# First round of a softmax-weighted window sum fed to a gated MLP: products transposed and added up by TensorE, GpSimd on the second half

## The edit

In the first round VectorE alone forms the seven products of the first half, each over all four tokens (768 elements per partition), and adds nothing. TensorE transposes each product and adds it up in PSUM: eight transposes for each of two groups of 64 rows per tap, into four banks. GpSimd does the second half alone, as soon as the rest of x has landed. The loads are reordered: first the halo, then the first half of x, then the first weights, then the rest of x. The two weight matrices are split into high and low in four parts of four tiles, on ScalarE and VectorE, between the duos of the first round. That round is taken out of the loop on TensorE, ScalarE and VectorE. TensorE runs 16 pairs of matmuls on the identity before the products are there, and the fill of duo 0 starts its passes as their inputs come and ends before duo 1's begins.

```diff
@@ -31,12 +31,16 @@
 
 ATTN_STEPS = 2 * K - 2
-SPLIT = 3
+TAP_BUFS = 5
+WARM_PAIRS = 16
 TILES = FF // P
 
+
 EARLY = 4
-TILES_OF = [slice(0, EARLY), slice(EARLY, TILES)]
-COLS_OF = [slice(0, EARLY * P), slice(EARLY * P, FF)]
+GROUPS = TILES // EARLY
+TILES_OF = [slice(g * EARLY, (g + 1) * EARLY) for g in range(GROUPS)]
+COLS_OF = [slice(g * EARLY * P, (g + 1) * EARLY * P) for g in range(GROUPS)]
+LOADS = [(TILES_OF[0], COLS_OF[0]), (slice(EARLY, TILES), slice(EARLY * P, FF))]
 TA, TB = "TA", "TB"
 GROUP_SLOTS = list(range(12)) + [TA, TB] + list(range(12, TILES))
 SLOTS = len(GROUP_SLOTS)
...
+def first_a(t):
+
+    return t.work_all[:, 2 * N:4 * N].rearrange("p (r n c) -> p r n c", r=2, c=DB)[:, :, 0:GT, :]
+
+
+def first_b(t, odd):
+
+    cols = t.sums_all[odd * DB:(odd + 1) * DB, 0:2 * N].rearrange("p (r i o c) -> p r i o c", r=2, o=2, c=DB)
+    return cols[:, :, 0:GT // 2, odd, :]
+
+
+def by_rows_a(ap):
+    return ap.rearrange("p (n r c) -> p r n c", r=2, c=DB)
+
+
+def by_rows_b(ap):
+    return ap.rearrange("p i (r c) -> p r i c", r=2)
+
+
 def across_taps(ap):
 
     return ap.unsqueeze(2).broadcast_to([P, TOKENS * H, K])
 
-def attend(eng, t, prods, accs, half, t0, t1, step, steps, ready):
...
+def x_tap(t, half, k):
+    return by_head(t.x_in[:, (half * GT + k) * D:(half * GT + k + GT) * D])
+
+
+def w_tap(t, half, k):
+    w = by_tap(t.w_soft[:, half * GT * HK:(half + 1) * GT * HK])
+    return w[:, :, k:k + 1].broadcast_to([P, GT * H, G])
+
+
+def attend(eng, t, prods, accs, half, step, steps, ready):
...
@@ -185,20 +206,21 @@
                      in_dram(dram.window_weights, HK, q * (RUNS * TOKENS * HK), TOKENS * HK)).then_inc(s.w_loaded, 16)
 
     load_window_weights(0)
-    sp.dma_start(t.x_in[:, HALO * D:], in_dram(dram.x, D, 0, TOKENS * D)).then_inc(s.x_loaded, 16)
-
     for r0, r1 in ((1, RUNS // 2 + 1), (RUNS // 2 + 1, RUNS)):
         sp.dma_start(t.x_in[B * r0:B * r1, 0:HALO * D],
                      in_dram(dram.x, D, (TOKENS * r0 - HALO) * D, HALO * D, r0, r1)).then_inc(s.x_loaded, 16)
+    sp.dma_start(t.x_in[:, HALO * D:(HALO + GT) * D], in_dram(dram.x, D, 0, GT * D)).then_inc(s.x_loaded, 16)
 
     for part in range(2):
-        cols, tiles = COLS_OF[part], TILES_OF[part]
+        tiles, cols = LOADS[part]
         sp.dma_start(t.w_in_raw[:, 0, cols], dram.w_in[0:DA, cols]).then_inc(s.w_in_loaded[part], 16)
         for half in range(2):
             sp.dma_start(t.w_in_raw[half * DB:(half + 1) * DB, 1, cols],
                          dram.w_in[DA:D, cols]).then_inc(s.w_in_loaded[part], 16)
         sp.dma_start(t.w_out_raw[:, tiles, :],
                      dram.w_out.rearrange("(j p) d -> p j d", p=P)[:, tiles, :]).then_inc(s.w_out_loaded[part], 16)
+        if part == 0:
+            sp.dma_start(t.x_in[:, (HALO + GT) * D:], in_dram(dram.x, D, GT * D, GT * D)).then_inc(s.x0_rest_loaded, 16)
 
     def load_next(q):
         sp.wait_ge(s.w_shifted, q + 1)
@@ -215,7 +237,7 @@
 
     for half in range(2):
         sp.sem_inc(s.stored[half], 16)
-    sp.wait_ge(s.attn0_ready, 4)
+    sp.wait_ge(s.tap_ready, K)
     load_next(0)
     with sp.Fori(0, PAIRS - 2) as q:
         store(q, 0)
...
-    attend(nc.gpsimd, t, t.pool_prod, t.pool_acc, 0, SPLIT, GT, s.pool_step, 0, s.attn0_ready)
-    attend(nc.gpsimd, t, t.pool_prod, t.pool_acc, 1, 0, GT, s.pool_step, ATTN_STEPS, s.attn_ready)
+    attend(nc.gpsimd, t, t.pool_prod, t.pool_acc, 1, s.pool_step, 0, s.attn_ready)
     with pool.Fori(1, PAIRS) as q:
         for half in range(2):
             if half == 0:
...
+    def w_in_hi(group):
+        act.wait_ge(s.w_in_loaded[group > 0], 48)
+        nc.scalar.copy(t.w_in[:, 0, :, COLS_OF[group]], t.w_in_raw[:, :, COLS_OF[group]]).then_inc(s.w_in_hi, 1)
+
+    def w_out_hi(group):
+        act.wait_ge(s.w_out_loaded[group > 0], 16)
+        nc.scalar.copy(t.w_out[:, TILES_OF[group], 0:D], t.w_out_raw[:, TILES_OF[group], :]).then_inc(s.w_out_hi, 1)
+
     softmax_exp(0)
-    def w_in_hi(part):
-        act.wait_ge(s.w_in_loaded[part], 48)
-        nc.scalar.copy(t.w_in[:, 0, :, COLS_OF[part]], t.w_in_raw[:, :, COLS_OF[part]]).then_inc(s.w_in_hi, 1)
-
-    def w_out_hi(part):
-        act.wait_ge(s.w_out_loaded[part], 16)
-        nc.scalar.copy(t.w_out[:, TILES_OF[part], 0:D], t.w_out_raw[:, TILES_OF[part], :]).then_inc(s.w_out_hi, 1)
-
     w_in_hi(0)
     w_out_hi(0)
+    act.wait_ge(s.first_transposed, K)
+    nc.scalar.copy(by_rows_a(t.xt_a[:, 0, 0, :]), first_a(t)).then_inc(s.xt_hi_ready, 1)
+    for odd in range(2):
+        nc.scalar.copy(by_rows_b(block_b(t, 0, odd, odd)), first_b(t, odd)).then_inc(s.xt_hi_ready, 1)
     w_in_hi(1)
-    act.wait_ge(s.transposed_a, 1)
-    x_hi(0, TA, t.work[BANKS - 2])
-    act.wait_ge(s.transposed_b, 1)
-    x_hi(0, TB, t.work[BANKS - 1])
-    w_out_hi(1)
-    for d in range(FIRST_DUO):
+    for d in range(FIRST_DUO + DUOS):
         duo(0, d)
-    with act.Fori(0, PAIRS - 1) as q:
+        if d < GROUPS - 1:
+            w_out_hi(d + 1)
+        if d < GROUPS - 2:
+            w_in_hi(d + 2)
+    with act.Fori(1, PAIRS - 1) as q:
         for d in range(FIRST_DUO, FIRST_DUO + DUOS):
             duo(q, d)
     for d in range(FIRST_DUO, FIRST_DUO + DUOS):
...
 
-    def w_out_lo(part):
-        tiles = TILES_OF[part]
-        dve.wait_ge(s.w_out_hi, part + 1)
+    def w_out_lo(group):
+        tiles = TILES_OF[group]
+        dve.wait_ge(s.w_out_hi, group + 1)
         nc.vector.tensor_tensor(t.w_out[:, tiles, D:], t.w_out_raw[:, tiles, :], f32(t.w_out[:, tiles, 0:D]),
                                 ALU.subtract).then_inc(s.w_out_lo, 1)
...
@@ -425,18 +450,29 @@
     dve.wait_ge(s.w_soft_ready, 1)
     dve.wait_ge(s.x_loaded, x_loads(0))
     dve.wait_ge(s.halo_zeroed, 1)
-    attend(nc.vector, t, t.dve_prod, t.dve_acc, 0, 0, SPLIT, s.dve_step, 0, s.attn0_ready)
+
+    for k in range(K):
+        if k >= TAP_BUFS:
+            dve.wait_ge(s.first_transposed, k - TAP_BUFS + 1)
+        nc.vector.tensor_tensor(by_head(t.tap[:, k % TAP_BUFS, :]), x_tap(t, 0, k), w_tap(t, 0, k),
+                                ALU.mult).then_inc(s.tap_ready, 1)
     w_in_lo(0)
-    for i, what in enumerate((TA, TB)):
-        dve.wait_ge(s.xt_hi_ready, 2 * i + 1)
-        x_lo(0, what, t.work[BANKS - 2 + i])
+    dve.wait_ge(s.xt_hi_ready, 1)
+    nc.vector.tensor_tensor(by_rows_a(t.xt_a[:, 0, 1, :]), first_a(t), f32(by_rows_a(t.xt_a[:, 0, 0, :])),
+                            ALU.subtract).then_inc(s.xt_lo_ready, 1)
+    for odd in range(2):
+        dve.wait_ge(s.xt_hi_ready, 2 + odd)
+        nc.vector.tensor_tensor(by_rows_b(block_b(t, 0, odd, 1 - odd)), first_b(t, odd),
+                                f32(by_rows_b(block_b(t, 0, odd, odd))), ALU.subtract).then_inc(s.xt_lo_ready, 1)
+    w_out_lo(0)
     w_in_lo(1)
-    w_out_lo(0)
-    duo(0, 0)
-    w_out_lo(1)
-    for d in range(1, FIRST_DUO):
+    for d in range(FIRST_DUO + DUOS):
         duo(0, d)
-    with dve.Fori(0, PAIRS - 1) as q:
+        if d % 2 == 0 and d < 2 * GROUPS - 2:
+            w_out_lo(d // 2 + 1)
+        if d % 2 == 1 and d < 2 * GROUPS - 4:
+            w_in_lo(d // 2 + 2)
+    with dve.Fori(1, PAIRS - 1) as q:
         for d in range(FIRST_DUO, FIRST_DUO + DUOS):
             duo(q, d)
     for d in range(FIRST_DUO, FIRST_DUO + DUOS):
...
                 for i in range(GT if what == TA else GT // 2)]
+
+    def transpose_tap(k):
+
+
+
+        starts = [n * D for n in range(GT)] + [n * D + (DA - DB if n % 2 else DA) for n in range(GT)]
+        for i, start in enumerate(starts):
+            n = i % GT
+            for r in range(2):
+                rows = ROWS[r]
+                bank = t.work[2 + r] if i < GT else t.sums[r]
+                ins = nc.tensor.matmul(bank[:, n * DB:(n + 1) * DB],
+                                       t.tap[rows, k % TAP_BUFS, start:start + P], t.ident[rows, rows],
+                                       is_transpose=True, start=(k == 0 and n == 0), stop=(k == K - 1 and n == GT - 1))
+        ins.then_inc(s.first_transposed, 1)
 
     def transpose_first(half, bank_a, bank_b):
 
...
@@ -563,15 +614,31 @@
         fill_second(q, d, last)
         multiply(q, parts_after(d, 1), 0, turns_before(q, d, 1))
 
+    def first_fill(d):
+
+        waits = [(s.xt_hi_ready, 1), (s.w_in_lo, 1), (s.xt_lo_ready, 1), (s.xt_lo_ready, 3), None]
+        passes = [0, 2, 1, 3, 4]
+        both = list(zip(products(2 * d, 0), products(2 * d + 1, 1)))
+        for i, wait in zip(passes, waits):
+            if wait is not None and d == 0:
+                pe.wait_ge(*wait)
+            nc.tensor.matmul(*both[i][0], start=(i == 0), stop=False)
+            ins = nc.tensor.matmul(*both[i][1], start=(i == 0), stop=False)
+        ins.then_inc(s.filled_first, 1)
+
     pe.wait_ge(s.ident_ready, 1)
-    pe.wait_ge(s.attn0_ready, 4)
-    transpose_first(0, t.work[BANKS - 2], t.work[BANKS - 1])
-    transpose_second(0, t.work[BANKS - 2], t.work[BANKS - 1], 1)
-    pe.wait_ge(s.w_in_lo, 1)
```

(73 more changed lines are left out.)

## The computation

```python
# x (4, 4096, 192), weight_gen (4, 4096, 8, 7), all float32
w = np.exp(weight_gen - np.max(weight_gen, axis=-1, keepdims=True))
w = w / (np.sum(w, axis=-1, keepdims=True) + 1e-09)
x_pad = np.concatenate([np.zeros((B, 6, D)), x], axis=1)
idx = np.arange(S)[:, None] + np.arange(7)[None, :]
x_unf = x_pad[:, idx, :].reshape(B, S, 7, 8, 24)
out = np.einsum('bshk,bskhg->bshg', w, x_unf)
# MLP: x = out as (16384, 192), w_in (192, 2048), w_out (2048, 192)
h = x @ w_in
g = h * np.clip(h + 3.0, 0.0, 6.0) / 6.0
return g @ w_out
```

## Where the time went without the edit

| | |
|---|---|
| time, median of 3 | 1189.2 us |
| the profiled execution's own time | 1187.49 us |
| its span | 1185.5 us |
| TensorE matmul busy | 1151.4 us, 97% |
| TensorE weight load busy | 1070.8 us, 90% |
| VectorE busy | 818.9 us, 69% |
| GpSimd busy | 690.7 us, 58% |
| ScalarE busy | 662.0 us, 56% |
| granted TensorE clock, mean | 0.999 of full speed |

### Profiler output for the unedited kernel

The page is one execution under the profiler, slowest core; times in us unless marked ns, Lnnn a source line. Parts: engine busy times, 40 slices in busy tenths (PEclk is TensorE's granted clock), DMA queues, the critical chain, the costliest instruction groups (busy, mean ns, idle before and its releaser), DMA issues.

```text
span 1185.5 us, 33838 instructions
## 1 busy us (share of the span) xinstructions
PE 1151.4 (97%) x13696; PEld 1070.8 (90%) x13696; DVE 818.9 (69%) x1362; ACT 662.0 (56%) x1269; POOL 690.7 (58%) x455
## 2 busy tenths in 40 slices
PE   1899999999999999999999999999999999999998
PEld 1799999999999999999999999999999999999997
DVE  7966767667676767667677676776767667676664
ACT  3555555555555555555555555555556555555554
POOL 7794581927739195590936729186490945819200
PEclk9999999999999999999999999999999999999999
DMA  6101010010100101001010100101001010100000
GB/s 185 48 23 61 0 47 33 21 60 21 46 13 21 60 21 60 0 21 60 21 60 21 46 13 21 60 21 60 0 21 60 21 60 6 46 28 13 15 15 14
DMA packets 12077, 42.18 MB, mean 36 GB/s; under 512 B 1183, under 2 KB 5279, under 8 KB 10139
## 3 DMA queue, kind: packets, MB, share of 16 engines
q1 hardware_dynamic: 12059, 41.93, 10.0%
HBM read 29.34 MB, written 12.58 MB: 35 GB/s over the span
## 4 chain that ended last, share of the span: by engine, by line
PE 96%; DVE 2%; POOL 1%; issue 0%; DMA 0%; ACT 0%; DVEq 0%; ACTq 0%
PE sums L548 34%; PE work L512 16%; PE sums L551 15%; PE work L526 14%; PE work L527 9%; PE work L513 7%; PE work L477 1%; PE work L464 0%; DVE w_out L419 0%; POOL pool_acc L166 0%; POOL pool_prod L164 0%; DVE w_in L413 0%; DMA w_raw<-weight_gen_dram 0%; PE work L463 0%; DVE g_lo L362 0%
## 5 line engine op out<-in xcount | busy, mean ns | idle before, releaser
L548 PE MATMUL sums<-w_out,g_hi 64*128 64x384 f32 x4096 | 631.0, 354 | 3.9 <-DVE g_lo L362 3.3
L551 PE MATMUL sums<-w_out,g_lo 64*128 64x192 f32 x4096 | 536.1, 247 | 0.0
L357 DVE SCALAR_TENSOR_TENSOR work<-relu,work 128x512 f32<-128x512 f32 x512 | 331.3, 693 | 280.9 <-ACT relu L261 279.7
L261 ACT ACTIVATE relu<-work 128x512 f32<-128x512 f32 x512 | 279.4, 601 | 349.6 <-PE work L527 346.5
L548 PEld LDWEIGHTS sums<-w_out,g_hi 64*128 64x128 f32 x4096 | 410.2, 184 | 23.3 <-issue 3.5
L551 PEld LDWEIGHTS sums<-w_out,g_lo 64*128 64x128 f32 x4096 | 415.7, 187 | 0.0
L266 ACT CAST g_hi<-work 128x512 fp32r<-128x512 f32 x512 | 300.6, 587 | 76.7 <-DVE work L357 74.0
L362 DVE TENSOR_TENSOR g_lo<-work,g_hi 128x512 fp32r<-128x512 f32 x512 | 330.1, 686 | 14.1
L166 POOL TENSOR_TENSOR pool_acc<-pool_acc,pool_prod 128x768 f32<-128x768 f32 (+1 forms) x160 | 295.5, 1847 | 0.0
L159 POOL TENSOR_TENSOR pool_acc<-x_in,w_soft 128x768 f32<-128x768 f32 (+1 forms) x32 | 50.0, 1563 | 410.8 <-DVE w_soft L351 403.8
L164 POOL TENSOR_TENSOR pool_prod<-x_in,w_soft 128x768 f32<-128x768 f32 (+1 forms) x160 | 248.7, 1555 | 0.0
(11 more groups left out here) (47 smaller groups left out, 954.3 us busy)
## 6 DMA issues: line engine op xcount, KB each, us to landing
x_in<-x_dram SPq DMA_DIRECT2D x15, 1344.0 KB, 6.0
out_dram<-out_stage SPq DMA_DIRECT2D x32, 384.0 KB, 2.8
w_raw<-weight_gen_dram SPq DMA_DIRECT2D x16, 224.0 KB, 3.0
w_out_raw<-moe_w_out_dram SPq DMA_DIRECT2D x1, 1152.0 KB, 13.8
x_in<-x_dram SPq DMA_DIRECT2D x1, 768.0 KB, 4.7
w_in_raw<-moe_w_in_dram SPq DMA_DIRECT2D x1, 768.0 KB, 9.1
w_in_raw<-moe_w_in_dram SPq DMA_DIRECT2D x2, 384.0 KB, 10.6
w_out_raw<-moe_w_out_dram SPq DMA_DIRECT2D x1, 384.0 KB, 6.8
```

The costliest lines, as they stand in the source:

```text
L261: nc.scalar.activation(t.relu[:, m % 2, :], t.work[m % BANKS][:], ACT.Relu, bias=3.0).then_inc(s.relu_ready, 1)
L357: nc.vector.scalar_tensor_tensor(bank[:], t.relu[:, m % 2, :], 6.0, bank[:], ALU.min, ALU.mult).then_inc(s.gated, 1)
L548: nc.tensor.matmul(t.sums[n][:, 0:2 * D], t.g_hi[rows, m % G_SLOTS, n * P:(n + 1) * P], t.w_out[rows, j, :], start=(j == 0 and part == 0), ...
L551: ins = nc.tensor.matmul(t.sums[n][:, D:2 * D], t.g_lo[rows, m % G_SLOTS, n * P:(n + 1) * P], t.w_out[rows, j, 0:D], start=False, stop=las ...
```

## Forecast, written ahead of the run

TensorE has no waits worth naming in the loop, so only the start can pay: 7.2 us plus some 3.5, less about 2, plus 1, summed as 9.5 us, giving 1179.7 us, range 1176.5 to 1184.

## Timing with the edit

The edit saved 0.53% of the run time.

The changed kernel takes 1180.84 us (median of 5, 1179.24 to 1186.6) against 1188.7 us (median of 5, 1187.74 to 1190.04): a ratio of 0.9947, with an interval from 0.993 to 0.9964. A second measurement gave 1181.1 us (median of 6, 1178.86 to 1184.78) against 1187.8 us, and again 0.9947 (0.9933 to 0.9961). It is faster by 6.7 to 7.9 us. Its 11 times lie between 1178.86 and 1186.6 us, 2 of them above 1184.5 us.

The account below looks back on a forecast made before the run.

Parts of the forecast that it names:

- The forecast's terms, 7.2 and 3.5 less 2 plus 1: At the start: window sum 7.2 us, weight quarters 3.5, about 2 given back, smoother second gate and earlier clock 1; stated sum 9.5.
- Products to the last transpose: First half's window sum: last product near 15.5 us, TensorE done near 17.5 instead of 24.7, 7.2 us sooner.
- GpSimd's start: First round: GpSimd waits for the rest of x, starting near 13 us, when five of the products are done.
- To the first gate: Start up to the first gate: 7.2 us from the window sum, some 3.5 us more from splitting weights in quarters.
- The quarters: Weight splitting: some 3.5 us gained before the first gate; quarters in four duos beside GpSimd give back about 2.
- The 1 us for a smoother second gate and an earlier clock: At the start: the smoother second gate and earlier clock are together worth 1 us.
- Nothing in the loop changes.: Loop after the start: TensorE has no waits worth naming there, so the change leaves it as it was.
- The other side: Loop: longer straight code or buffers in another phase cost 1%, 4.4 to 4.45 us per duo, 1192 us; chance slower 0.03.

## Review

### Why the prediction was right

**The main cause.** The gain is a shorter start: VectorE forms seven products and no sums, TensorE adds them up while transposing, and the transposed sum is there at 14.9 us instead of 24.7. In the execution at the loop's usual pace the first half's output was staged at 67.2 us against 73.6 before, 6.4 us sooner, and the span was 6.7 us shorter (1178.8 against 1185.5). With the new window sum but the weights in two parts and the first round in the loop, the kernel took 4.6 us less than before; with the window sum as before and the rest of the change kept, it took 1187.56 us against 1187.8, nothing. The forecast was 9.5 us, 1179.7 us; measured were 6.7 to 7.9 us, a median of 1180.84 and again 1181.1. (The forecast's terms, 7.2 and 3.5 less 2 plus 1, add up to 9.7.)

**Products to the last transpose.** Forecast: the last product near 15.5, TensorE done near 17.5 instead of 24.7, 7.2 us sooner. Measured: 14.1 and 14.9 us in one execution of the changed kernel, 14.0 and 14.7 in the other, 9.8 and 10.0 us sooner. Of the 2.6 us between the forecast and the first of them, 1.4 lie in the products: they began at 7.95 us, where the kernel before waited for x until 9.42, as the first half of x is now loaded by itself, and GpSimd delayed none of them. The other 1.2 lie behind them: eight pairs of transposes took 0.7 us at the full clock, where up to 1.3 was assumed (where the granted clock was half they took 1.12 us). In three executions of variants that left this part as it is, TensorE was done at 16.3, 16.5 and 18.0 us, because GpSimd fell in among the products: in the last of them three took 5.4 us instead of 2.7. GpSimd's start, forecast near 13 us, lay between 12.2 and 15.1, by the arrival of the rest of x.

**To the first gate.** Forecast: 7.2 and 3.5, 10.7 us sooner. Measured: 10.9 (23.3 against 34.2 us) in one execution, 7.7 in the other, and 9.9 in two of kernels that differ only in the order of TensorE's pairs. The terms inside were not those forecast. In the changed kernel the second part of w_in was there at 20.8 or 22.6 us and was split by both engines ahead of the first gate; the load took the place of the window sum as the bound. This wait was not in the forecast. With the products and transposes 2.6 and 2.8 us ahead of the forecast, the first gate was 0.2 us ahead of it in one execution and 3.0 behind in the other, so the way from the transposes to the first gate took 2.4 and 5.8 us more than forecast. That the total came near 9.5 us is in part luck: these two errors stood against each other. In the two at 9.9 us the load came at 18.9 and 19.4 us, and it was VectorE that was late, busy until 21.85 us with w_out beside GpSimd.

**The quarters.** They were to bring 3.5 us to the first gate and give back about 2 behind it. What they gave back was well sized for the changed kernel: by the gate of duo 5, 1.9 and 1.2 us of the lead were gone in its two executions, though 2.9 in the two with another order of the pairs. The 1 us for a smoother second gate and an earlier clock is not seen: TensorE waited from 21.5 to 28.7 us in one execution and lost the full clock, and without the warming matmuls the time was the same (1181.63 us). By themselves the quarters brought nothing: with the window sum made as before the first gate did come 3.3 us sooner, but only 0.35 us of that were left at the gate of duo 5. The window sum without the quarters gave 4.6 us where the forecast had 7.2. What was mis-sized, then, is the work of VectorE between the transposes and duo 5, which goes back to back from the first gate to 51 or 53.5 us, until 42 us beside GpSimd, and behind a late load: with most of GpSimd's work of that stretch left out the time was 1177.05 us, about 4 us lower.

**"Nothing in the loop changes."** This was wrong for one execution seen. In the profiled one of 1186.6 us each half took 36.07 us instead of 35.77, and 7 of the 8.7 us of the start were lost; in the next, of 1180.56 us, the loop was as before. No execution of the kernel before was seen to keep the longer pace, but single halves of it have it. The range held the median because such times are the minority: 2 of 11 were above it, 1186.6 us and one of 1184.78 us that has no trace. Issuing the lower rows' matmul first in the fills gave 1179.56 us with four times within 1.4 us, issuing the upper rows' first everywhere 1183.39 us, but the intervals of both overlap that of the changed kernel. Why an execution falls into one pace or the other is open.

**The other side.** The loop 1% slower, at 1192 us, did not come; the longer pace is 0.8% of a half and left 1186.6 us.

### What to carry to other kernels

When a chain at the start is shortened, look for what will now arrive last: here the second weight load, which stood in both engines' queues ahead of work that was ready. Two engines that work at once on SBUF operands can take turns: here that cost some 4 us, and holding GpSimd back by 5 us cost nothing, with a median of 1179.28 us. A lead at the start counts only as far as the next saturated engine passes it on, so read it at the first output that is staged, not at the first gate: with GpSimd held back and duo 0 gated ahead of the late weights, the first gate came 3.4 and 6.7 us sooner than in the two executions of the changed kernel, and the first output 0.4 and 2.7.

### What the runs showed that was not expected

- **Two paces of one loop.** The same code ran its halves at 35.77 or 36.07 us, 7.4 us between two executions from the first staged output to the last. In the slower one the matmuls of the two row groups start together in every pair. But the kernel before has halves of 35.82 us in which all pairs start together, and halves of 35.77 and of 36.02 us with the same share of them, 56%; so the way the pairs start does not by itself set the pace. Within a fill 512-column passes follow each other by 0.23 to 0.26 us at both paces. The Trainium skill (TensorE: Matmul & The Clock Gate, "Wait — 56ns, not 53.3ns?") gives 215.7 ns from start to start for 512 columns at the full clock; these passes, in two row groups, take longer.
- **The clock.** Where TensorE stood still from 21.5 to 28.7 us the granted clock fell, and the passes of the next fill followed each other by 0.43 us, then by 0.23 again: its levels of 1.2 and 2.4 GHz. The kernel before also has steps of 0.43 us at 27.6 to 31.9 us while its profile shows a granted clock of 1.00 there. By the same section of the Trainium skill 512 columns take 426.7 ns at the lower level, and the trace agrees; so in that stretch the pace is to be trusted and not the clock's row. Two passes of the kernel before:

```profile
27.61 0.62 PE L512 MATMUL work<-xt_a,w_in 64*128 64x512 f32 x1
...
28.04 0.62 PE L512 MATMUL work<-xt_a,w_in 64*128 64x512 f32 x1
```

- **Turns, not sharing.** A quarter of w_out takes VectorE 0.95 us alone and 1.3 to 2.6 us beside GpSimd, and a product of GpSimd 1.54 and up to 2.53. That each waits for the other's whole operation is worked out from rows of the kernel before: GpSimd's add, begun at 28.42 us, ended at 33.37, 1.7 us after VectorE's w_in operation (26.93 to 31.67), and VectorE's w_out operation, begun at 31.59, ended 0.8 us after that add.
